# Second phase of a two-layer kernel on one core: weight preparation, gated rows and token splits put in another order

## The edit

- **Weights.** A second buffer `stage1` takes the weights of pairs 3 and 5 (inside an area the first phase used); SP loads stage 3 and 4 right behind `w_out`. `wc_sums(2)` moves into the last tile of the first phase, `wc_high(2)` and `wc_low(2)` into pair 0, `wc_sums(3)` and `wc_high(3)` to pair 0 and `wc_low(3)` to pair 1; `wc_high(4)`, `wc_high(5)` end pairs 2 and 3, their low parts lie in pairs 3 and 4 between the combines.
- **`w_out`.** `wo2_high` is spread over pair 0 (one behind p6's copy, ahead of the first Silu) and pair 1 (two).
- **Gated rows.** The gate-value product and the split go by quarters (f, half): (0,0), (1,0), (1,1), (0,1). The first two lie in the pair itself, the others in the next. `piece` follows: first 8 pieces on the first 512 tokens, both f, then 8 on the rest.
- **Token splits.** In the pair before a new block (`into`) and the first one of it (`onto`) the splits of ACT and DVE are interleaved with the rest in the order in which the products need them; in `onto` `copy_out` of the first half comes straight behind the Silus.
- **Norms.** In the first phase `sum_squares` and all that follows it come one step `u` earlier; for the last tile they lie in pairs 0 to 2 at other places, with PSUM bank 7.

The diff, cut: where old lines of the two pair loops are replaced by "...", they are in the listing above.

```diff
-stage = at("stage", A0 + 71680, [P, 7, 2, P])
+stages = [at("stage0", A0 + 71680, [P, 7, 2, P]), at("stage1", B0 + 22528, [P, 7, 2, P])]
...
-inv_rms = at("inv_rms", B0 + 110592, [P, TOK])
+inv_rms = at("inv_rms", B0 + 124384, [P, TOK])
...
-    return 4 if t == TILES - 1 else y_bank(t)
+    return 7 if t == TILES - 1 else y_bank(t)
+def stage_of(j):
+    return stages[1] if j in (3, 5) else stages[0]
+def wait_stage(engine, j):
+    engine.wait_ge(stage_loaded[1 if j in (3, 5) else 0], 64 * {0: 1, 1: 2, 2: 3, 3: 1, 4: 4, 5: 2}[j])
+def pieces_of(T):
+    early = [(f, c) for f in (0, 1) for c in range(min(NCH, half(T) // P))]
+    early += [(f, c) for c in range(half(T) // P, NCH) for f in (0, 1)]
+    return early + [(f, c) for f in (1, 0) for c in range(NCH, chunks(T))]
+EARLY = 2 * NCH
...
     def load_stage(j):
-        if j:
-            sp.wait_ge(wc_split, 2 * j)
+        if j == 3:
+            sp.wait_ge(filled, U1 * TILES)
+        elif j:
+            sp.wait_ge(wc_split, {1: 2, 2: 4, 4: 6, 5: 8}[j])
         for m in range(2):
             for h in range(2):
                 f = (2 * j + h) * P
-                sp.dma_start(stage[:, 2 * h:2 * h + 2, m, :],
-                             wgv[m][:, :, f:f + P]).then_inc(stage_loaded, 16)
+                sp.dma_start(stage_of(j)[:, 2 * h:2 * h + 2, m, :],
+                             wgv[m][:, :, f:f + P]).then_inc(stage_loaded[1 if j in (3, 5) else 0], 16)
...
     sp.wait_ge(xc_split, 7)
     sp.dma_start(wo2_raw[:], wo2_v).then_inc(wo2_loaded, 16)
+    load_stage(3)
+    load_stage(4)
     sp.wait_ge(wo2_split, 3)
     load_x(1)
-    load_stage(3)
+    load_stage(5)
     store_x(TILES - 1)
-    load_stage(4)
-    load_stage(5)
...
     def wc_high(j):
-        act.wait_ge(stage_loaded, 64 * (j + 1))
+        wait_stage(act, j)
         act.wait_ge(wsum_ready, 4 * (j + 1))
         if j >= 2:
             act.wait_ge(used, U1 * TILES)
-        if j >= 4:
+        if j == 5:
             act.wait_ge(x_stored, 16 * TILES)
-        copy(wc_hi[j][:], stage[:]).then_inc(wc_hi_ready, 1)
+        copy(wc_hi[j][:], stage_of(j)[:]).then_inc(wc_hi_ready, 1)
...
+    def h_high(r, f, h):
+        n = half(r // PAIRS)
+        act.wait_ge({(0, 0): h11_ready, (1, 0): h21_ready, (1, 1): h22_ready, (0, 1): h12_ready}[f, h], r + 1)
+        if r:
+            act.wait_ge(h_used, 2 * r if h else 2 * r - 1)
+        cell = slice(h * n, (h + 1) * n)
+        copy(h_hi[:, f, cell], cg[:, f, cell]).then_inc(h_hi_ready, 1)
     def copy_out(T, i):
-        if i == 0:
-            act.wait_ge(o_half, T + 1)
-        else:
-            act.wait_ge(h_used, 2 * PAIRS * (T + 1))
+        act.wait_ge(h_used, 2 * PAIRS * (T + 1) - (1 if i == 0 else 0))
         if T:
             act.wait_ge(out_stored, 32 * T)
...
-            if u == 11:
+            if u == 10:
                 root_mean_square(t - 1)
-            if u == 13:
+            if u == 12:
                 spread_rows(t - 1)
...
+        into, onto = j == PAIRS - 1 and T + 1 < WTILES, j == 0 and T > 0
+        if onto:
+            xc_high(T, "p5")
+            xc_high(T, "p3")
+            h_high(r - 1, 1, 0)
+        elif r:
+            h_high(r - 1, 1, 1)
+        if r == 1:
+            y_squares_high(TILES - 1)
         spare(s1, "p1", c11_ready, G, n, 0, s1_ready)
...
+        if onto:
+            h_high(r - 1, 1, 1)
+        elif r:
+            h_high(r - 1, 0, 1)
         spare(s7, "p7", c22_ready, G, n, 3, s7_ready)
         spare(s2, "p6", c21_ready, G, n, 0, s2_ready)
...
+        if onto:
+            h_high(r - 1, 0, 1)
         if r == 0:
...
+            wc_high(2)
+            wo2_high(0)
+        if r == 2:
+            spread_rows(TILES - 1)
         act.wait_ge(c11_ready, G + 1)
         nc.scalar.activation(cg[:, 0, 0:n], cg[:, 0, 0:n], ACT.Silu).then_inc(silu11_ready, 1)
...
         act.wait_ge(c21_ready, G + 1)
         act.wait_ge(c22_ready, G + 1)
         nc.scalar.activation(cg[:, 1, 0:2 * n], cg[:, 1, 0:2 * n], ACT.Silu).then_inc(silu2_ready, 1)
         act.wait_ge(made["p3"], G + 1)
+        if r:
+            act.wait_ge(h_lo_ready, 4 * r)
         nc.scalar.activation(cg[:, 0, n:2 * n], ps[:, 0, 0:n], ACT.Silu).then_inc(silu12_ready, 1)
+        if onto:
+            copy_out(T - 1, 0)
+        if r == 0:
+            copy_y(TILES - 1)
+        if r == 1:
+            wo2_high(1)
         G += 1
         spare(s1, "p1", c11_ready, G, n, 1, s1_ready)
...
+        if into:
             xc_high(T + 1, "p1")
+            xc_high(T + 1, "p2")
         spare(s7, "p7", c22_ready, G, n, 3, s7_ready)
...
         spare(s2, "p6", c21_ready, G, n, 1, s2_ready)
...
+        if into:
             xc_high(T + 1, "p7")
             xc_high(T + 1, "p6")
             xc_high(T + 1, "p4")
...
         if r == 0:
...
+            y_squares(TILES - 1)
+        h_high(r, 0, 0)
+        if r == 0:
+            wc_high(3)
+        if r == 1:
             wo2_high(2)
...
             root_mean_square(TILES - 1)
...
+        if r in (2, 3):
+            wc_high(r + 2)
+        if not into:
+            h_high(r, 1, 0)
         if j == 0 and T:
...
             copy_out(T - 1, 1)
     r = PAIRS * WTILES - 1
...
+    h_high(r, 1, 1)
+    h_high(r, 0, 1)
...
+    def h_low(r, f, h):
         n = half(r // PAIRS)
...
+        dve.wait_ge(h_hi_ready, 4 * r + {(0, 0): 1, (1, 0): 2, (1, 1): 3, (0, 1): 4}[f, h])
+        cell = slice(h * n, (h + 1) * n)
+    def multiply11(r):
+        n = half(r // PAIRS)
+        dve.wait_ge(silu11_ready, r + 1)
+        dve.wait_ge(c11_ready, 2 * r + 2)
+        nc.vector.tensor_tensor(cg[:, 0, 0:n], cg[:, 0, 0:n], cv[:, 0, 0:n], ALU.mult).then_inc(h11_ready, 1)
+    def multiply2(r, h):
+        n = half(r // PAIRS)
+        cell = slice(h * n, (h + 1) * n)
+        dve.wait_ge(silu2_ready, r + 1)
+        dve.wait_ge(c22_ready if h else c21_ready, 2 * r + 2)
+        nc.vector.tensor_tensor(cg[:, 1, cell], cg[:, 1, cell], cv[:, 1, cell],
+                                ALU.mult).then_inc(h22_ready if h else h21_ready, 1)
...
+            if u == 10:
+                transpose_sums(t - 1)
             if u == 11:
-                transpose_sums(t - 1)
-            if u == 12:
                 correct_rms(t - 1)
+            if u == 13:
+                transpose_rows(t - 1)
             if u == 14:
-                transpose_rows(t - 1)
-            if u == 15:
                 normalise(t - 1)
+            if t == TILES - 1 and u == 3:
+                wc_sums(2)
...
+        into, onto = j == PAIRS - 1 and T + 1 < WTILES, j == 0 and T > 0
         more = T + 1 < WTILES
...
+        if onto:
+            xc_low(T, "p6")
+            multiply2(r - 1, 0)
+            multiply2(r - 1, 1)
+            xc_low(T, "p4")
+            h_low(r - 1, 0, 0)
             multiply12(r - 1)
...
+            h_low(r - 1, 1, 0)
             xc_low(T, "p5")
...
+            h_low(r - 1, 1, 1)
+            xc_low(T, "p3")
+            dve.wait_ge(h_lo_ready, 4 * r - 1)
+            combine11(cg, r, 0)
+            combine22(cg, r, 0)
+            combine21(cg, r, 0)
+            h_low(r - 1, 0, 1)
+        else:
+            if r:
+                h_low(r - 1, 1, 0)
+                multiply2(r - 1, 1)
+                multiply12(r - 1)
+                h_low(r - 1, 1, 1)
+                dve.wait_ge(h_lo_ready, 4 * r - 2)
+            combine11(cg, r, 0)
+            if r:
+                h_low(r - 1, 0, 1)
+            if r == 0:
+                wc_low(2, 0)
+                wc_low(2, 1)
+            if r == 1:
+                y_squares_low(TILES - 1)
+            if r == 2:
+                correct_rms(TILES - 1)
+            if T == 0 and j in (1, 3, 4):
+                wc_low({1: 3, 3: 4, 4: 5}[j], 0)
+            combine21(cg, r, 0)
+            if r:
+                dve.wait_ge(h_lo_ready, 4 * r - 1)
+            combine22(cg, r, 0)
+        if r == 0:
+            wc_sums(3)
+            wo2_low(0)
+        if r == 1:
+            transpose_sums(TILES - 1)
+            wo2_low(1)
+        if r == 2:
+            wc_sums(4)
+            transpose_rows(TILES - 1)
+        if r == 3:
+            wc_sums(5)
+        if more and 2 <= j <= 4 and T:
+            xc_sum(T + 1, j - 2)
+        if r == 4:
+            for i in range(3):
+                xc_sum(1, i)
+        combine11(cv, r, 1)
+        if into:
+            xc_low(T + 1, "p1")
+            xc_low(T + 1, "p2")
+        multiply11(r)
+        if T == 0 and j in (1, 3, 4):
+            wc_low({1: 3, 3: 4, 4: 5}[j], 1)
+        if r == 2:
+            normalise(TILES - 1)
+        if not into:
+            h_low(r, 0, 0)
+        combine21(cv, r, 1)
         if r == 0:
             y_squares_sum(TILES - 1)
...
+        if into:
+            xc_low(T + 1, "p7")
+        else:
+            multiply2(r, 0)
+        combine22(cv, r, 1)
         if r == 1:
...
+            wo2_low(2)
         if more and j == 4:
             xc_sum(T + 1, 3)
```

(39 more changed lines are left out.)

114 lines of the change are left out of this document (14 added, 100 removed).

## The computation

```python
xn = x / rms * rms_g                     # x: 6016 x 256, from attention and a first feed-forward layer
g = xn @ w_gate                          # 256 x 1536
silu = g * (1.0 / (1.0 + np.exp(-g)))
val = xn @ w_val                         # 256 x 1536
return (silu * val @ w_out)              # 1536 x 256, fp32
```

## The kernel as it stood

| | |
|---|---|
| median of 3 runs | 1213.43 us (1213.39 to 1215.29) |
| the profiled execution | 1217.51 us |
| its span | 1215.7 us |
| mean granted TensorE clock | 0.985 |
| busy: TensorE, DVE, ACT | 1170.0, 853.1, 616.8 us |
| DMA | 46.86 MB, mean 39 GB/s |

### Profiler output for the unedited kernel

The page is one execution under the profiler, slowest core; times in us unless marked ns, Lnnn a source line. Parts: engine busy times, 40 slices in busy tenths (PEclk is TensorE's granted clock), DMA queues, the critical chain, the costliest instruction groups (busy, mean ns, idle before and its releaser), DMA issues.

```text
span 1215.7 us, 15480 instructions
## 1 busy us (share of the span) xinstructions
PE 1170.0 (96%) x5918; PEld 991.0 (82%) x5918; DVE 853.1 (70%) x1259; ACT 616.8 (51%) x969; POOL 1.0 (0%) x9
## 2 busy tenths in 40 slices
PE   8999999999999999999987989999999999999997
PEld 7868888888888888888866768887888888888986
DVE  6567788788788899898756565566666556556554
ACT  5444554554554554465554445455445445445543
POOL 0000000000000000000000000000000000000000
PEclk9999999999999999999987999999999999999998
DMA  9600010020010011000111002002002001000100
GB/s 349 230 1 18 18 53 18 18 70 18 18 36 18 18 53 35 13 19 18 62 43 48 18 1 70 1 1 70 1 1 70 1 1 49 18 1 1 35 1 31
DMA packets 34891, 46.86 MB, mean 39 GB/s; under 512 B 2050, under 2 KB 25346, under 8 KB 34818
## 3 DMA queue, kind: packets, MB, share of 16 engines
q1 hardware_dynamic: 34818, 45.88, 11.2%
HBM read 33.56 MB, written 12.32 MB: 38 GB/s over the span
## 4 chain that ended last, share of the span: by engine, by line
PE 89%; DVE 8%; DMA 1%; issue 1%; ACT 1%; SPq 0%; DVEq 0%; ACTq 0%
PE ps L878 14%; PE ps L880 14%; PE ps L879 14%; PE ps L975 9%; PE ps L977 8%; PE ps L976 8%; PE ps L996 6%; PE ps L998 5%; PE ps L1000 5%; PE ps L1013 3%; PE ps L899 1%; DVE h_lo L714 1%; DVE cv L709 1%; PE ps L891 1%; DVE cg L853 1%
## 5 line engine op out<-in xcount | busy, mean ns | idle before, releaser
L975 PE MATMUL ps<-xc_hi,wc_hi 128*128 128x512 f32 (+1 forms) x504 | 207.7, 412 | 23.9 <-DVE wc_lo L682 14.2
L369 ACT ACTIVATE act_sb<-ps 128x512 f32<-128x512 f32 (+1 forms) x192 | 112.9, 588 | 219.3 <-PE ps L880 219.1
L977 PE MATMUL ps<-xc_hi,wc_lo 128*128 128x512 f32 (+1 forms) x504 | 199.1, 395 | 0.0
L976 PE MATMUL ps<-xc_lo,wc_hi 128*128 128x512 f32 (+1 forms) x504 | 199.0, 395 | 0.0
L709 DVE TENSOR_TENSOR cv<-ps,s 128x512 f32<-128x512 f32 (+1 forms) x108 | 73.3, 680 | 175.6 <-PE ps L977 171.9
L610 DVE SCALAR_TENSOR_TENSOR act_sb<-act_sb 128x512 f32<-128x512 f32 (+1 forms) x192 | 129.9, 677 | 72.2 <-ACT act_sb L369 70.5
L996 PE MATMUL ps<-wo_hi,h_hi 128*128 128x256 f32 x564 | 163.6, 290 | 12.4 <-DVE h_lo L714 12.4
L998 PE MATMUL ps<-wo_lo,h_hi 128*128 128x256 f32 x564 | 160.7, 285 | 0.0
L1000 PE MATMUL ps<-wo_hi,h_lo 128*128 128x256 f32 x564 | 160.5, 285 | 0.0
L878 PE MATMUL ps<-v_hi,w_hi 128*128 128x512 f32 (+1 forms) x384 | 149.9, 390 | 0.0
L352 ACT ACTIVATE s<-ps 128x512 f32<-128x512 f32 (+1 forms) x216 | 122.9, 585 | 51.1 <-PE ps L977 45.5
(11 more groups left out here) (104 smaller groups left out, 1673.1 us busy)
## 6 DMA issues: line engine op xcount, KB each, us to landing
v_raw<-in_v_dram SPq DMA_DIRECT2D x11, 512.0 KB, 3.9
x_scratch<-y_sb SPq DMA_DIRECT2D x11, 512.0 KB, 3.3
out_dram<-out_sb SPq DMA_DIRECT2D x11, 512.0 KB, 2.9
qk_sb<-in_q_dram SPq DMA_DIRECT2D x10, 512.0 KB, 11.4
qk_sb<-in_k_dram SPq DMA_DIRECT2D x10, 512.0 KB, 12.2
xraw<-x_scratch SPq DMA_DIRECT2D x10, 512.0 KB, 4.7
w_in_raw<-in_moe_w_in_dram SPq DMA_DIRECT2D x4, 512.0 KB, 10.6
wo_raw<-in_moe_w_out_dram SPq DMA_DIRECT2D x4, 512.0 KB, 10.8
```

The source lines that it names most:

```text
L975: nc.tensor.matmul(dst, w_h, x_h, start=fresh, stop=False, skip_group_check=True)
L976: nc.tensor.matmul(dst, w_h, x_l, start=False, stop=False, skip_group_check=True)
L977: nc.tensor.matmul(dst, w_l, x_h, start=False, stop=True, skip_group_check=True).then_inc(made[p], 1)
```

## On the chip

Change in run time: -3.1%.

| | before | after |
|---|---|---|
| median (4 runs each) | 1214.36 us (1213.39 to 1215.60) | 1176.42 us (1175.06 to 1178.69) |
| the profiled execution, its span | 1217.51, 1215.7 us | 1175.06, 1173.1 us |
| mean granted TensorE clock of that | 0.985 | 0.997 |

The ratio is 0.9689, with an interval of 0.9668 to 0.9709: faster, by 37.9 us on these medians. The forecast was 1169.6, so 6.8 us too low, within its range of 1162 to 1182.

What follows compares the result with a forecast made beforehand. TensorE was taken as the bound, busy 1170.0 of 1215.7 us, leaving only its waits and half-clock time to gain. Terms +3.1 - 25.8 - 13.5 - 7.6 = -43.8 gave a median of 1169.6 us, range 1162 to 1182.

Steps and rivals of the forecast that it cites:

- Part 1: Pairs 1 to 5 of the first block: all four waits for weights go, 80.5 us against 106.33, -25.8.
- Part 2: Pair 0: `wo2_high(0)` ahead of the Silus and a later last combine cost time, +3.1 us.
- Part 3: Plain pairs: quarter copies let p1's copy end earlier, 15.70 to 15.48 us; -5.3 in blocks 1 to 4, -1.6 in the last.
- Part 4: Block boundaries: split waits go, a 0.75 us wait comes; -8.4 us, with plain pairs -13.5 over blocks 1 to 4.
- rival E: Every pair: p1's copy queues behind a quarter copy waiting for DVE, so p6 waits; slower, 1222 us at 1.5 each; chance 0.02.
- Part 5: The last pieces: quarters ready, 5.3 us instead of 10.42, -5.1; the last block in all -7.6.
- First phase: Before pair 0: earlier `sum_squares` and added DVE work taken to cost 0, bounds 0 and +2 us.
- on the median, 4.1 lower: Closing conversion: from a profiled execution of 1173.7 us to a median of 1169.6, using before's median of 1213.4.
- A: Plain pairs stay at 15.70 us since p6's delay is not the copy's: +6.9, 1176.5 us; chance 0.17.
- B: Start goes worse: late `w_out` or more waits in pairs 1 and 2, 1177 us; squares needing table loads, 1170.9; chance 0.14.
- C: Late `stage` loads or `wc_high` bring the four weight waits back: half of the pairs 1 to 5 gain lost, 1182.5 us; chance 0.06.
- D: The new waits forecast in pair 0 and at block boundaries don't appear: -3.1 - 3.8, 1163 us; chance 0.11.

Runs made afterwards that it cites:

- Experiments 2 and 3: Kernel after, `wc_low(3)` to `wc_low(5)` back at the end of the pair before; 3 also puts multiplies ahead of them. Pairs 1 to 5: 86.45 and 95.07 us, against 81.25.
- Experiments 5 and 7: Kernel after, pair 0: `h_low(0,0)` behind the last combine, 22.33 us against 22.97; or both gate combines ahead of `wc_low(2)`, 0.8 us gained in pair 0.
- experiment 6: Kernel after with the load of `w_out` issued in the last tile of the first phase, ahead of a store: pair 0 took 23.74 us.
- experiment 4: Kernel after with both quarter copies ahead of p1's copy, except in a block's first pair: plain pairs 15.75 to 15.86 us against 15.48, span 1186.1.
- relaid_2: Kernel after with pairs 0 to 3 reordered, earlier loads, later `copy_out` and last block's pieces 2, 2, 3: median 1159.12 us, ratio to before 0.9532.
- combines_ahead_of_wclow: Kernel after with both gate combines ahead of `wc_low(2)` in pair 0: 0.8 us gained in pair 0 and 1.4 in pair 1.
- after_again: The kernel after, unchanged, profiled and timed again: median 1176.28 us (4 runs), ratio to before 0.9674; its profiled execution 1175.67 us.
- copyout_later: Kernel after with `copy_out` of the first half behind p1's second copy in a block's first pair: one execution, 1172.22 us.

## Afterwards

### Why the prediction was right, and where it was not

- **Part 1, right.** -25.1 for -25.8. No wait for `wc_lo` is left; pairs 3, 4 and 5 take 15.47, 15.47 and 15.68 where 15.5 stood, pair 2 16.19 where 16.2 stood, by the one wait that was forecast, of p6 of m 0 for `s` (at 641.12 in TensorE's timeline). It is listed at 0.45 and costs 0.7. Pair 1 is the one miss, 18.44 for 17.8. Its two waits are where the walk had them, ahead of p6 and of p3 of m 1, but cost 0.35 and 0.6 instead of 0.2 and 0.4; and the walk's own terms add up to 18.05, of which I took 17.8 without a reason. Experiments 2 and 3 show the mechanism for three of the four waits.
- **Part 2, right, in part by luck.** +3.2 for +3.1. Both p3 came when the walk said, 608.99 for 609.0 and 619.20 for 619.1, and pair 1 at 620.0 for 620.3. It was the one part that said a well-meant move would cost, and it was right since it followed both queues to their end rather than costing the moved work alone. Experiments 5 and 7 show the places. But one link of the walk failed: it began the path with the wait for `w_out`, and with the load moved ahead nothing was gained (experiment 6). And the closeness is luck of the clock: the five other profiles in which pair 0 has the same queues give 23.33 to 24.01 us, that is +3.6 to +4.2 on the 19.77 of before, with the same two waits.
- **Part 3, right.** 15.70 became 15.48 (15.46 to 15.49), and experiment 4 turns it back.
- **Part 4, the term that was too large.** Blocks take 93.95 to 94.14 and not 93.6. The new wait was forecast at 0.75 and is 0.5, but the pair around it takes 16.37 to 16.68, not 16.23, and the pair before takes 15.59 to 15.68 where I had put a plain 15.48. I had worked out the waits and taken it that a pair without one takes 15.48. The pair before a block has no listed wait, but its p6 of m 0 starts late by 0.1 and its second matmul by another 0.1, a delay of the kind of part 3. The timelines of ACT and TensorE in pair 5:
```profile
686.56 0.63 ACT L370 ACTIVATE h_hi<-cg 128x512 fp32r<-128x512 f32 x1 [1.87 <-DVE cg L753]
687.10 0.58 ACT L370 ACTIVATE s<-ps 128x512 f32<-128x512 f32 x1
...
687.73 0.50 PE L1050 MATMUL ps<-xc_hi,wc_hi 128*128 128x512 f32 x1
688.07 0.40 PE L1051 MATMUL ps<-xc_lo,wc_hi 128*128 128x512 f32 x1
```
  The quarter copy ahead of p1's waits for DVE's multiply until 0.99 us into the pair, where it does so until 0.50 in pair 3 (by the same timeline); in DVE's list `xc_sum(T + 1, 3)` stands ahead of that multiply here and in no plain pair. That is rival E in small: ACT's copy queued behind a copy that waits for DVE. It was read from the trace, and not tried. In the first pair of a block the matmul gap behind the 0.51 wait is 0.89, 0.66 over the usual, and the next 0.34: 0.8 in all for a listed 0.5. All four blocks together missed by 1.5 us. No run put the half rows or the old order of the token splits back, so the gain of this part rests on the windows and waits of the two profiles.
- **Part 5 and the last block, right.** -8.4 for -7.6: the last pieces take 5.27 where 5.3 stood, the first pair 15.32 where 15.85 stood, what comes after the pieces 0.5 less; the other pairs gave 1.3 where 1.6 stood. This was not tried by a run either.
- **First phase.** -0.4 for 0, within its own scatter of 3 us.
- **The step that failed** is the last one: "on the median, 4.1 lower". The sum gave 1173.7 for a profiled execution, and that was 1175.06, close also because misses offset each other: pair 1 and the blocks took longer than forecast, by 0.6 and 1.5 us, the last block and the first phase less, by 0.8 and 0.4. But the median of after is 1.4 above its own profiled execution and not 4.1 below. I had carried over, as if it belonged to the kernel, the place of one execution in the scatter of three others. Of the 6.8 us by which the forecast was low, 1.4 is the sum and 5.5 this step. The 13 and 10 later runs of before have medians of 1216.48 and 1216.95, and single ones of it beside the experiments took 1212.83 to 1217.17, so the 1213.4 lies at the low end of its scatter. Whether that scatter shrinks with the clock's falls is not shown: 4 later runs of after span 1175.67 to 1177.00 where 13 of before in the same hour span 1212.71 to 1219.16, but the first 4 runs of after span 3.6 us and those of before 2.2, and `relaid_2`, with no fall in its profile, still spans 3.1 in 4 runs. A part of it lies outside the waits of the second phase: the first phase alone differs by up to 3.1 us between profiles, being longest (598.44 to 599.02) in the three in which the clock read 0.91 over the first 20 us.

**The rivals.** A (plain pairs stay at 15.70) is out by the windows. B named two things: more waits behind pair 0, where there are two listed ones, 0.45 us in pair 1 and 0.45 in pair 2, and the forecast had both; and `w_out` late, which did not happen: its load took 8.5 us as against 8.4, with stage 3 issued right behind it. Its form by which squares need a table load is out too: the square at 614.80 has no ACT_TABLE_LOAD ahead of it, and neither has the Silu after it. The Trainium skill (ScalarE: Activation LUTs, Table sets: the hidden batching unit) does not list square among what every set has; here Square ran behind Silu without a load. C is out, as the wait for `wc_lo` did not return; D too, since the waits it denied are both there. E did not come as a whole, but experiment 4 shows how near it lay: one copy of 0.5 us more ahead of p1's and every plain pair is slower than before the change.

**The table load.** It took 1.28 us again, at 608.51, with the Silu at 609.80 right behind. The Trainium skill (ScalarE: Activation LUTs, What ACT_TABLE_LOAD costs) has about 2.66 us for a switch with its drain; by that, an estimate, the Silu would have come at 611.2, and the trace does not agree.

### What to carry to other kernels

With hand-ordered queues, put first in each queue what another engine waits for, and follow both queues to the end of the stage: a wait removed from one queue (3.90 to 0.95 us) may come back at the other (3.49) and give 0.8. Price a wait of TensorE above its listed length, here 0.8 us for 0.5, 1.6 for 1.0 and 4.6 for 2.8, the last with a fall of the clock. Set profile against profile and median against median, and don't take the gap between one profiled execution and three runs for a constant of the kernel.

### What the runs showed of the hardware that was not expected

- **The same wait does not always bring the clock down.** In the profiles of this study the clock never fell behind a wait of 1.9 us or less that stood alone in the second phase, and it fell each time at those of 3.26 to 4.65, in some profiles while the wait still ran. Of the waits between, some brought it down and some did not: 3.19 yes, 3.21 no, 2.06 yes, 2.07 no (the kernel before, twice); 2.37 no (`combines_ahead_of_wclow`), 2.43 yes (the end of the kernel before). The whole time follows: of the 23 later runs of before, the fastest (1212.71 and 1213.00) had a mean granted clock of 0.990 and the slowest (1219.16 and 1219.61) 0.985. What decides between the two was not found.
- **When it falls and how long it stays down varies too.** With the same waits and queues pair 0 took 22.97 us at 0.93 in after, 23.33 at 0.89 in `after_again` and 23.85 in `copyout_later`, whose window is:
```profile
597.26:621.11 23.85, 16.37 (x62) 12.48 (x61) 15.14 (x25) 14.25 (x19) 0.00 (x0) 0.86 0.45 132
```
- **A wait costs more than its listed length even at full clock**: 0.15 us ahead of the matmul (a gap of 0.89 with a listed 0.51, of 1.44 with 1.04, where 0.23 is usual) and 0.1 behind it, since the second matmul comes 0.33 us after the first, as in the earlier trace rows. The second is also the sign by which a late start shows that no list of waits names.
